# Rank counting by seven matmuls, positions earlier, and the first weight split later, in a routed expert kernel

**Profiler page.** How to read it: one execution, slowest core, us unless ns; L and a number is a source line. 1 busy time by engine, 2 the same in 40 slices (tenths; PEclk the granted TensorE clock), 3 DMA queues, 4 the chain that set the end, 5 groups by cost and what they waited for, 6 DMA issues and landing times. The chain is left out here.

```text
span 982.5 us, 17253 instructions
## 1 busy us (share of the span) xinstructions
PE 882.6 (90%) x5515; PEld 776.5 (79%) x5515; DVE 671.1 (68%) x1178; ACT 537.7 (55%) x1059; POOL 496.9 (51%) x289
## 2 busy tenths in 40 slices
PE   2787979747998999999999899999999999999993
PEld 2575868635887898888889688899899899888883
DVE  5899999964455454554534777777777777777773
ACT  2343435312433344343434777787787877887871
POOL 4777769867168266666700322452542633623622
PEclk9799798877999999999999999999999999999997
DMA  6475746555154153445520300100100100100000
GB/s 183 136 229 160 222 137 169 175 183 170 42 171 153 51 170 106 139 138 171 173 71 26 106 1 1 41 24 0 49 16 0 65 0 0 65 0 0 33 1 32
DMA packets 31283, 88.60 MB, mean 90 GB/s; under 512 B 3856, under 2 KB 16112, under 8 KB 31216
## 3 DMA queue, kind: packets, MB, share of 16 engines
q1 hardware_dynamic: 19216, 65.71, 21.9%
q10 hardware_dynamic: 8928, 12.45, 3.9%
q0 software_dynamic: 3072, 9.59, 2.6%
HBM read 70.37 MB, written 17.36 MB: 89 GB/s over the span
## 5 line engine op out<-in xcount | busy, mean ns | idle before, releaser
L426 POOL TENSOR_TENSOR gl<-gg,gh 128x512 fp32r<-128x512 f32 x96 | 142.5, 1484 | 298.4 <-DVE gh L1010 298.4
L1252 PE MATMUL ps<-whi,gh 128*128 128x384 f32 x384 | 130.6, 340 | 5.9 <-POOL gl L426 5.5
L995 DVE SCALAR_TENSOR_TENSOR am<-tn,yz 128x512 f32<-128x512 f32 x96 | 122.7, 1278 | 14.7 <-ACT yz L643 13.7
L1254 PE MATMUL ps<-whi,gl 128*128 128x384 f32 x384 | 129.2, 336 | 0.0
L1253 PE MATMUL ps<-wlo,gh 128*128 128x384 f32 x384 | 129.2, 336 | 0.0
L1000 DVE SCALAR_TENSOR_TENSOR am<-am,yz 128x512 f32<-128x512 f32 x96 | 71.8, 748 | 76.2 <-ACT am L623 76.2
L1157 PE MATMUL ps<-xh,whi 128*128 (+1 forms) x288 | 116.6, 405 | 4.8 <-DVE gg L1006 4.3
L1158 PE MATMUL ps<-xl,whi 128*128 (+1 forms) x288 | 114.5, 398 | 0.0
L384 POOL TENSOR_TENSOR wlo<-raw,whi 128x1536 fp32r<-128x1536 f32 x32 | 113.1, 3535 | 2.7
L1159 PE MATMUL ps<-xh,wlo 128*128 (+1 forms) x288 | 114.1, 396 | 0.0
L623 ACT ACTIVATE am<-am,cst 128x512 f32<-128x512 f32 x96 | 69.4, 723 | 71.7 <-DVE am L995 71.7
(11 more groups left out here) (153 smaller groups left out, 1996.0 us busy)
## 6 DMA issues: line engine op xcount, KB each, us to landing
raw<-in_wall SPq DMA_DIRECT2D x40, 768.0 KB, 4.3
rkb<-in_rk SPq DMA_DIRECT2D x16, 672.0 KB, 6.3
xg<-expert_rows ACTq DMA_DIRECT2D x31, 198.0 KB, 2.5
expert_out<-yo ACTq DMA_DIRECT2D x31, 194.0 KB, 2.9
decay<-in_wdec SPq DMA_DIRECT2D x16, 338.6 KB, 3.5
vt_in<-in_vt SPq DMA_DIRECT2D x16, 336.0 KB, 6.4
xin<-expert_out SPq DMA_DIRECT2D x6, 776.0 KB, 4.7
vb<-in_vv SPq DMA_DIRECT2D x16, 288.0 KB, 5.7
```

Source lines behind the costliest of these rows:

```text
L426: nc.gpsimd.tensor_tensor(gl[:, f % 4], gg[:, :], gh[:, f % 4].bitcast(F32), ALU.subtract).then_inc(s_gl, 1)
L995: nc.vector.scalar_tensor_tensor(out=am[:, par], in0=tn[:, par], scalar=4.0, in1=yz[:, par], op0=ALU.add, op1=ALU.mult).then_inc(s_a, 1)
L1252: pe.matmul(o, high, hi, start=(f == 0), stop=False)
L1254: last = pe.matmul(o, low, hi, start=False, stop=(f == FT2 - 1))
```

**Timings so far.**

| what | value |
|---|---|
| median of 3 runs | 987.26 us (984.37 to 987.5) |
| the profiled execution | 984.37 us, span 982.5 us |
| TensorE busy | 882.6 us (90%) |
| VectorE busy | 671.1 us (68%) |
| ScalarE busy | 537.7 us (55%) |
| GpSimd busy | 496.9 us (51%) |

**Reference program.**

```python
for t in range(S):                     # B=4, H=8, S=768, D=48
    cur = einsum('bhd,bhe->bhde', u[None] * k_t, v_t)
    y[:, :, t] = einsum('bhd,bhde->bhe', r_t, state + cur)
    state = w_t[:, :, :, None] * state + einsum('bhd,bhe->bhde', k_t, v_t)
x = y.transpose(0, 2, 1, 3).reshape(3072, 384)
logits = (x / |x|) @ (emb / |emb|).T / tau      # 8 experts
e = argmax(logits); gate = softmax(logits)[e]
x = gate * (relu(x @ w1[e]) @ w2[e])            # 384 -> 1024 -> 384
h = x @ w_in                                    # 384 -> 2048
out = (h * tanh(softplus(h))) @ w_out
```

**Patch.**

- `counts` issues seven matmuls in place of two. Before, VectorE first made a running sum over the chunks by a scan (`earlier`), with the start row carried in column 0 of `onehot`, and one matmul with `ones` took the sums of all earlier chunks. Now there is no scan; one matmul with `strict` and six with `ones`, over 48, 40, ... 8 columns, add up in PSUM, and the running start rows are kept in `base_e` on VectorE.
- `positions` has five operations in place of four, and in the loop it stands ahead of `states` and `bonus` and no longer behind them.
- The split of the last two pieces of the first expert's weights moves one iteration later; the low part of the last one stands at the start of VectorE's last iteration, ahead of `outputs`.
- ScalarE loads the rows of the second tile ahead of the cast `x_high(0, 0)`, and so waits for the table before that cast.
- GpSimd waits for the row numbers once per batch, and for the table only after the split of the second expert's weights. TensorE drops its waits on `s_rt` and `s_r` ahead of `updates` and of the first `turn_x`.

```diff
-    RT_PICK, RT_ALL = 7, 11
+    RT_PICK, RT_ALL = 6, 11
-    FIRST_SPLIT = (SLOTS - 5, SLOTS - 4, SLOTS - 3, SLOTS - 2)
+    FIRST_SPLIT = (SLOTS - 5, SLOTS - 4, SLOTS - 2, SLOTS - 1)
...
         def scatter(t):
             pool.wait_ge(s_clear, 16 * E)
-            pool.wait_ge(s_rt, RT_ALL * (t // CH + 1))
             pool.wait_ge(s_rows, 2 * PAIRS * (t // CH + 1) - 1 + t % CH // HALF)
...
-        for t in range(NT):
-            scatter(t)
-
-        pool.wait_ge(s_r, R_TAB)
+        for b in range(B):
+            pool.wait_ge(s_rt, RT_ALL * (b + 1))
+            for t in range(CH * b, CH * b + CH):
+                scatter(t)
+
         pool.wait_ge(s_lo, PIECES + 2)
...
         rows_in(0, 0)
-        x_high(0, 0)
         act.wait_ge(s_r, R_TAB)
         rows_in(1, 1)
+        x_high(0, 0)
...
         def choose(b):
...
-            nc.vector.tensor_tensor(chosen_at, over_tiles(rev), over_experts(best[:, 1]), ALU.is_equal).then_inc(s_rt, 1)
-            dve.wait_ge(s_rt, done + 6)
-            nc.vector.tensor_tensor_scan(earlier[:, :, :].rearrange("p e t -> p (e t)"),
-                                         cst[:, C_SUM:C_SUM + (CH + 1) * E],
-                                         onehot[:, :, :].rearrange("p e t -> p (e t)"), 0.0,
-                                         ALU.mult, ALU.add).then_inc(s_rt, 1)
+            nc.vector.tensor_tensor(by_tile(onehot[:, 0]), over_tiles(rev), over_experts(best[:, 1]),
+                                    ALU.is_equal).then_inc(s_rt, 1)
...
         def positions(b):
...
-            nc.vector.tensor_tensor(place_, ranks[:, :, 0:CH].rearrange("p e t -> p t e"), chosen_at,
-                                    ALU.mult).then_inc(s_rt, 1)
-            dve.wait_ge(s_rt, done + 1)
-            nc.vector.tensor_reduce(best[:, 0], place_, AX.X, ALU.add).then_inc(s_rt, 1)
-            nc.vector.tensor_copy(onehot[0:1, :, 0], ranks[0:1, :, CH]).then_inc(s_rt, 1)
-            dve.wait_ge(s_rt, done + 2)
-            nc.vector.tensor_copy(pos_i[:, CH * b:CH * b + CH], best[:, 0]).then_inc(s_rt, 1)
+            dve.wait_ge(s_init, 2)
+            nc.vector.tensor_tensor(place_, by_tile(ps[:, BANK_U, COUNTS:COUNTS + CH * E]), over_tiles(base_e[:, :]),
+                                    ALU.add).then_inc(s_rt, 1)
+            dve.wait_ge(s_rt, done + 7)
+            nc.vector.tensor_tensor(base_e[:, :], base_e[:, :], ps[:, BANK_U, COUNTS + CH * E:COUNTS + CH * E + E],
+                                    ALU.add).then_inc(s_rt, 1)
+            nc.vector.tensor_tensor(onehot[:, 2], onehot[:, 2], onehot[:, 0], ALU.mult).then_inc(s_rt, 1)
+            dve.wait_ge(s_rt, done + 9)
+            nc.vector.tensor_reduce(best[:, 2], place_, AX.X, ALU.add).then_inc(s_rt, 1)
+            dve.wait_ge(s_rt, done + 10)
+            nc.vector.tensor_copy(pos_i[:, CH * b:CH * b + CH], best[:, 2]).then_inc(s_rt, 1)
...
         for it in range(-2, SLOTS):
+            if it in FIRST_SPLIT and it == SLOTS - 1:
+                first_low(FIRST_SPLIT.index(it))
...
             if 0 <= it + 1 < SLOTS:
+                if it >= PAIRS and it % PAIRS == 1:
+                    positions(it // PAIRS - 1)
                 states(it + 1)
                 bonus(it + 1)
-            if it >= PAIRS and it % PAIRS == 1:
-                positions(it // PAIRS - 1)
...
-            if it in FIRST_SPLIT:
+            if it in FIRST_SPLIT and it < SLOTS - 1:
                 first_low(FIRST_SPLIT.index(it))
...
-            need(pe, s_rt, RT_ALL * ((m + 1) // PAIRS - 1))
...
-            pe.matmul(ranks, ones, earlier[:, :, :].rearrange("p e t -> p (e t)"), start=True, stop=False, skip_group_check=True)
-            last = pe.matmul(ranks.rearrange("p (e t) -> p e t", e=E)[:, :, 0:CH], strict, onehot[:, :, 1:],
-                             start=False, stop=True, skip_group_check=True)
+            chosen = onehot[:, 0]
+            pe.matmul(ps[:, BANK_U, COUNTS:COUNTS + CH * E], strict, chosen, start=True, stop=False, skip_group_check=True)
+            for k in range(1, CH + 1):
+                last = pe.matmul(ps[:, BANK_U, COUNTS + E * k:COUNTS + E * (CH + 1)], ones, chosen[:, 0:E * (CH + 1 - k)],
+                                 start=False, stop=(k == CH), skip_group_check=True)
             last.then_inc(s_cnt, 1)
...
-        pe.wait_ge(s_rt, RT_ALL * B)
-        pe.wait_ge(s_r, 1)
         turn_x(0, 0, 16)
```

More of the change, by code:

```diff
@@ L65 @@
 C_BIAS = C_PIDX + 32
-C_FIRSTROW = C_BIAS + 8
-C_SUM = C_FIRSTROW + E
-CONSTS = C_SUM + (CH + 1) * E
+CONSTS = C_BIAS + 8
 T_ROW, T_WAIT, T_SLOT, T_OUT = range(4)
@@ L107, in routed_kernel @@
     tokb = at("tokb", [P, BT], I32)
+    base_e = at("base_e", [P, E])
     weights_at = place[0]
@@ L151, in routed_kernel @@
     taub = ar("taub", [P, 2])
[L152 to L155, removed]
+    best = ar("best", [P, 3, CH])
+    onehot = ar("onehot", [P, 3, CH * E])
     assert right[0] <= nc.sbuf_usable_end, (right[0], nc.sbuf_usable_end)
@@ L414, in replace @@
                 split(PIECES * e + k, k % 2, landed(e, k), slot, PCOLS * k)
+        pool.wait_ge(s_r, R_TAB)
         with pool.Fori(1, E // 2) as i:
@@ L698, in normalize_first @@
             nc.vector.memset(x_rows[:, NT - 1, 0:D + E], 0.0)
-            nc.vector.tensor_copy(onehot[:, :, 0], cst[:, C_FIRSTROW:C_FIRSTROW + E]).then_inc(s_init, 1)
+            nc.vector.tensor_copy(base_e[:, :], cst[:, C_REGION:C_REGION + E]).then_inc(s_init, 1)
             dve.wait_ge(s_esum, 1)
@@ L788, in over_tiles @@
             return ap.unsqueeze(1).broadcast_to([P, CH, E])
-        chosen_at = onehot[:, :, 1:].rearrange("p e t -> p t e")
         def choose(b):
             logit, done = x_rows[:, CH * b:CH * b + CH, D:D + E], RT_ALL * b
-            values_ = by_tile(value[:, :])
+            value = by_tile(onehot[:, 1])
             dve.wait_ge(s_lgp, 2 * PAIRS * (b + 1))
@@ L801, in choose @@
             dve.wait_ge(s_rt, done + 2)
-            nc.vector.tensor_tensor(values_, logit, over_experts(best[:, 0]), ALU.is_equal).then_inc(s_rt, 1)
+            nc.vector.tensor_tensor(value, logit, over_experts(best[:, 0]), ALU.is_equal).then_inc(s_rt, 1)
             dve.wait_ge(s_rt, done + 3)
-            nc.vector.tensor_tensor(values_, values_, over_tiles(rev), ALU.mult).then_inc(s_rt, 1)
+            nc.vector.tensor_tensor(value, value, over_tiles(rev), ALU.mult).then_inc(s_rt, 1)
             dve.wait_ge(s_rt, done + 4)
-            nc.vector.tensor_reduce(best[:, 1], values_, AX.X, ALU.max).then_inc(s_rt, 1)
+            nc.vector.tensor_reduce(best[:, 1], value, AX.X, ALU.max).then_inc(s_rt, 1)
@@ L807, in choose @@
             dve.wait_ge(s_rt, done + 5)
-            need(dve, s_init, 2)
-            nc.vector.tensor_tensor(chosen_at, over_tiles(rev), over_experts(best[:, 1]), ALU.is_equal).then_inc(s_rt, 1)
-            dve.wait_ge(s_rt, done + 6)
-            nc.vector.tensor_tensor_scan(earlier[:, :, :].rearrange("p e t -> p (e t)"),
-                                         cst[:, C_SUM:C_SUM + (CH + 1) * E],
-                                         onehot[:, :, :].rearrange("p e t -> p (e t)"), 0.0,
-                                         ALU.mult, ALU.add).then_inc(s_rt, 1)
@@ L816, in _ @@
-        ranks = ps[:, BANK_U, COUNTS:COUNTS + (CH + 1) * E].rearrange("p (e t) -> p e t", e=E)
+            nc.vector.tensor_tensor(by_tile(onehot[:, 0]), over_tiles(rev), over_experts(best[:, 1]),
+                                    ALU.is_equal).then_inc(s_rt, 1)
         def positions(b):
-            done = RT_ALL * b + RT_PICK
-            place_ = by_tile(value[:, :])
+            done = RT_ALL * b
+            place_ = by_tile(onehot[:, 2])
             dve.wait_ge(s_cnt, b + 1)
             dve.wait_ge(s_u, min(PAIRS * (b + 1) + 3, SLOTS))
-            nc.vector.tensor_tensor(place_, ranks[:, :, 0:CH].rearrange("p e t -> p t e"), chosen_at,
-                                    ALU.mult).then_inc(s_rt, 1)
-            dve.wait_ge(s_rt, done + 1)
-            nc.vector.tensor_reduce(best[:, 0], place_, AX.X, ALU.add).then_inc(s_rt, 1)
-            nc.vector.tensor_copy(onehot[0:1, :, 0], ranks[0:1, :, CH]).then_inc(s_rt, 1)
-            dve.wait_ge(s_rt, done + 2)
-            nc.vector.tensor_copy(pos_i[:, CH * b:CH * b + CH], best[:, 0]).then_inc(s_rt, 1)
+            dve.wait_ge(s_init, 2)
@@ L884, in _ @@
         nc.vector.tensor_copy(values[:, X_SLOT], cst[:, C_PARITY:C_PARITY + E])
-        link(nc.vector.tensor_tensor(count, ranks[:, :, CH], cst[:, C_REGION:C_REGION + E], ALU.subtract))
+        link(nc.vector.tensor_tensor(count, base_e[:, :], cst[:, C_REGION:C_REGION + E], ALU.subtract))
         link(nc.vector.tensor_tensor(grid, count.unsqueeze(2).broadcast_to([P, E, NT]),
@@ L1113, in counts @@
             pe.wait_ge(s_zz, (CH - 1) * min(PAIRS * (b + 1) + 2, SLOTS))
-            ranks = ps[:, BANK_U, COUNTS:COUNTS + (CH + 1) * E]
```

(7 more changed lines are left out.)

**Estimate beforehand.** Behind the hand-over to the experts TensorE was taken to set the pace, so a later entry shifts the end equally. Terms 1.3 + 0.9 + 0.9 = 3.1 us slower gave 990.4 us, range 987.2 to 993.5.

**Effect.** Run time went up by 0.87%.

Over 20 runs each, the kernel before took 984.38 us at the median (980.49 to 992.32) and the changed kernel 993.74 us (989.05 to 1003.49). The ratio is 1.0087 with a 95% interval of 1.0063 to 1.0111: slower by about 8.6 us (0.0087 x 984.4; the two medians lie 9.4 us apart), where about 3 us had been forecast. The median lies just above the forecast range, which ended at 993.5 us.

The account below looks back on a forecast made before the run.

Parts of the forecast that it names:

- The waits taken away are met long before.: On dropped waits: their values are reached long before, so removing them was put at no term in the sum.
- The table still ends behind the six scatters.: At the hand-over: VectorE's table stays hidden behind GpSimd's six scatters; no term in the sum.
- The second tile's rows ahead of the first cast: On ScalarE at the hand-over: the second expert row load moves where ScalarE waits anyway; size nothing.
- Seven matmuls: Last batch's ranks on TensorE: five more matmuls at 0.26 us each, uncovered by other work, about 1.3 us.
- The later split: Last piece of the first expert's weights: its low part delays VectorE's start on the last pair's output, about +0.9 us.
- Positions ahead of the bonus: Iteration of pair 13: small operations precede the bonus product that the next pair's transposes need, no scan hides them, about +0.9 us.

Follow-up runs that it names:

- the hand-over edits alone: Kernel before with GpSimd's table wait behind the split, ScalarE's ahead of the first cast, and one row-number wait per batch: 991.55 us, ratio 1.0079.
- the loop order alone: Kernel before with positions ahead of states and bonus, last two weight pieces split one iteration later, TensorE's `s_rt` wait dropped: 984.89 us, ratio 0.9984.

**Why the prediction was right in direction and wrong in its reasons.**

The direction came true mostly by luck: the forecast added up three terms (the seven counting matmuls, the later weight split, the earlier positions), and the main cause is in none of them. It is a race between two chains that both start at the last row numbers: VectorE's table, 8.3 to 8.5 us long where nothing disturbs it, and GpSimd's six scatters followed by the split of the second expert's weights. The change makes the scatters end 1.0 us sooner (one wait per batch in place of one per scatter) and takes away GpSimd's wait for the table ahead of the split. Then the split starts about 0.8 us before the table would be ready (7.73 us behind the row numbers, where the table took 8.49 us with GpSimd's wait for it put back), and five of VectorE's last operations on the table are held up behind GpSimd's: 1.4 to 3.5 us each in place of 0.2 us. The first expert matmul comes 21.76 us behind the row numbers and not 15.07 us. With GpSimd's wait for the table put back, the changed kernel took 987.55 us in place of 993.74 us, ratio to the kernel before 1.0012 (0.9985 to 1.0039). With the hand-over edits alone, and none of the counting or the loop order, the kernel before went from 984.90 to 991.55 us (1.0079, 1.0047 to 1.0110).

The Trainium skill bears on this: the page "SBUF — State Buffer", section "Who interferes with whom", says that GpSimd's ports are VectorE's second pair and an exclusive lock: a VectorE instruction with two SBUF inputs contends with a GpSimd instruction that reads SBUF, and copies, casts and `tensor_scalar` can contend in a mode that uses both ports; whichever issues first keeps the pair for its whole instruction, and the other blocks fully. The traces agree: the long operations had two SBUF inputs or were casts, and one that started at 226.30 us beside a GpSimd operation of 226.29 to 229.71 us ended at 229.75 us. By the profile's rough starts L901 does not fit, since it started 0.6 us ahead of the split and was held too. That it is the ports and not something else that the two engines share is the page's word; no run here separates it.

**"The waits taken away are met long before."** This is the step that failed. The forecast put the dropped waits at nothing, as if a wait that is met costs nothing and so does nothing; they held back the collision of 6 to 7 us. GpSimd's wait for the table was met 0.44 us before the split in the kernel before (220.44 against 220.88 us), which is not long: it was a fence 0.4 us from use. And the waits per scatter, of which five in six are met indeed, set when the scatters ended. With these waits put back into the changed kernel, and no other edit, the time fell to 987.75 us.

The collision could be foreseen from the trace of the kernel before: in its expert stage an 8-column operation of VectorE took 2.59 us and ended, at 230.95 us, with the GpSimd operation beside it (230.93 us). The same operation took 0.22 us at 250.05 us in that trace, where GpSimd had nothing beside it.

```profile
227.42 3.51 POOL L384 TENSOR_TENSOR wlo<-raw,whi 128x1536 fp32r<-128x1536 f32 x1
...
228.36 2.59 DVE L931 TENSOR_SCALAR shifted<-xg,gs 128x8 f32<-128x8 f32 x1
```

**"The table still ends behind the six scatters."** The prediction named the two chains but asked only what they cost on the path to the first rows. The forecast took the table as hidden behind the scatters, and it was so in the kernel before, by 0.41 us (220.44 against 220.85 us); in the changed kernel that margin was gone. What GpSimd does next, and on which operations of VectorE it falls, was not asked.

**The second tile's rows ahead of the first cast: "nothing".** With the table in time this holds: the kernel before with only GpSimd's wait for the table moved behind the split and ScalarE's ahead of the first cast took 984.28 us (0.9987, 0.9958 to 1.0016). With the table late it adds its own piece: VectorE was through with the table at 236.28 us and waited 1.85 us more for the cast, which ScalarE makes only behind the table wait and the load. It is part of the 8.95 us; the order of these two alone was not tried.

**Seven matmuls, +1.3 us.** The mechanism was right and the size depended on the clock. From the first counting matmul to the first operation of `positions` the kernel before took 0.68 us. The changed kernel with the table wait put back took 1.93 us, the matmuls 0.26 us apart as forecast (granted clock 1.00 over 212.8 to 213.8 us, and 0.50 from 214.3 us). The changed kernel as profiled took 3.19 us, with the matmuls 0.45 us apart: TensorE's granted clock was 0.50 over 212.8 to 216 us, the lower of its levels, 1.2 GHz and not 2.4 GHz. Just ahead it had 1.98 us of idle time in both kernels. The two matmuls of before took 1.12 us at 0.50 in the kernel with the loop order alone, so the term is about 1.3 us at the full clock and 2.1 us at the lower one. Timed alone, the seven matmuls gave 1.0006 (0.9984 to 1.0027), so the runs leave its share of the time open between nothing and 2.7 us.

**The later split, +0.9 us.** VectorE's last output addition was to wait for the low part. The trace bears it out: TensorE waited 0.90 us for the last output where the old order has 0.15 us, so 0.75 us; the four traces with the later split have 0.89 or 0.90 us.

**Positions ahead of the bonus, +0.9 us.** About 1 us of small operations was to stand in front of the transposes of the next pair. That was too much. From the output addition of slot 13 to the masks of slot 15 VectorE's line took 6.88 us before and 7.23 us with the loop order alone, so 0.35 us. The transposes did wait for the bonus product, 1.74 us with the loop order alone. But in the kernel before TensorE was busy turning rows back until 190.87 us, at its lower pace, and so could not start them much sooner. The two traces differ in clock here, so 0.35 us is a rough size. In the profiled execution of the changed kernel VectorE waited another 3.56 us at this place for counting and updates at the lower clock (granted 0.70 over 183 to 204 us); the same code with the table wait put back showed no such wait. But by the last two low parts both executions were level again (204.77 and 204.76 us), and this wait is not why the profiled execution lies near the top of its runs: from the first expert matmul to the end it took 758.1 us, where the other seven traces have 751.8 to 756.6 us. Loop order and later split together, timed alone, gave 0.9984 (0.9950 to 1.0017).

A fourth term is missing from the sum: the waits of the scatters, put at nothing, gave 1.1 us back where the table was not disturbed (13.98 us and not 15.07 us from the row numbers to the first expert matmul).

So the forecast of slower held, but the sum that stood for it is worth some 1 to 3 us: the two kernels that have everything but the collision (the changed kernel with GpSimd's table wait put back, or with the waits of the scatters) measured 1.0012 and 1.0028 of the kernel before, with intervals that reach together from 1.5 us less to 5.3 us more. The rest is the collision: 6 us by the medians (993.74 less 987.55 or 987.75), 6 to 7 us by the ratios (1.0087 less 1.0012 or 1.0028). The forecast also started from three runs with a median of 987.26 us, while 20 runs gave 984.38 us.

**What to carry to other kernels.**

- Before calling a removed wait free, look at how close it came to holding: read when its value was reached, when the next instruction of that engine started, and what else ran in between. A wait that is met 0.4 us early is a fence that the next small gain breaks.
- When an engine off the critical path is made faster, look up its next instructions and what they share with the engine on the path. Here 1 us saved on the scatters, with the wait for the table gone, cost 6 us, because a large GpSimd operation got ahead of a chain of 0.2 us operations on VectorE.
- Two edits that are each harmless can be the whole loss together. When single edits measure nothing, put back one edit at a time into the changed kernel too.

**What the runs showed of the hardware.**

- A short VectorE operation (32 columns, 0.19 us alone) beside a GpSimd operation of 3.4 us took 3.45 us, not a share more: it ended 0.04 us after the GpSimd operation. Five table operations took 11.7 us in this way (the sum of their lengths between 224.08 and 236.13 us), against 0.98 us in the kernel before. An 8-column `tensor_scalar` is held in the same way (2.59 us against 0.22 us).
- Six indirect DMAs with a wait for the row numbers ahead of each ended 1.0 us later behind the row numbers than six with one wait ahead of them all. The first started 0.77 or 0.78 us behind the row numbers and not 0.27 us, and the fourth took 1.58 to 1.60 us and not 0.97 or 0.98 us; this was so in the five traces that have the waits and in none of the three that have not. The other starts are 1.27 to 1.29 us apart with the waits and without (one of 1.35 us aside), so it is not a price on every wait that is met. Why the first and the fourth, no trace shows.
- The seven small matmuls with 128x128 weights were 0.26 us apart at the full clock whatever their columns (8 to 48; the changed kernel with the table wait put back, from 184.41 us), and 0.45 us at the lower one (the changed kernel, from 213.28 us).
